# Attention and two feed-forward layers on one core: one program for both layers, and a first batch with scores a tile ahead

**Profiler page.** The page is one execution under the profiler, slowest core; times in us unless marked ns, Lnnn a source line. Parts: engine busy times, 40 slices in busy tenths (PEclk is TensorE's granted clock), DMA queues, the critical chain, the costliest instruction groups (busy, mean ns, idle before and its releaser), DMA issues. The chain is left out here.

```text
span 1229.6 us, 21330 instructions
## 1 busy us (share of the span) xinstructions
PE 1123.3 (91%) x7472; PEld 1049.8 (85%) x7472; DVE 803.6 (65%) x2014; ACT 645.3 (52%) x1205; POOL 593.1 (48%) x642
## 2 busy tenths in 40 slices
PE   4777769999999999999999999769999999999997
PEld 3655669999999999999999999669898888989896
DVE  5777777676767766767640102457787878777785
ACT  3555556655656565656553334545454555555453
POOL 4555467867686767776754444412221222222121
PEclk9888889999999999999999999979999999999999
DMA  4332342212231212211111203510100001010000
GB/s 120 106 98 85 85 126 55 57 48 57 57 86 33 73 38 69 72 52 54 28 28 35 70 1 94 181 52 1 52 0 19 32 0 51 0 51 0 26 0 26
DMA packets 72899, 65.04 MB, mean 53 GB/s; under 512 B 25456, under 2 KB 58224, under 8 KB 72816
## 3 DMA queue, kind: packets, MB, share of 16 engines
q1 hardware_dynamic: 68064, 59.27, 16.9%
q10 hardware_dynamic: 4752, 4.72, 1.1%
HBM read 49.81 MB, written 14.16 MB: 52 GB/s over the span
## 5 line engine op out<-in xcount | busy, mean ns | idle before, releaser
L106 PE MATMUL hidden<-x_hi,w_hi 128*128 128x256 f32 (+1 forms) x960 | 292.8, 305 | 22.6 <-DVE x_lo L886 18.0
L107 PE MATMUL hidden<-x_lo,w_hi 128*128 128x256 f32 (+1 forms) x960 | 292.3, 304 | 0.0
L108 PE MATMUL hidden<-x_hi,w_lo 128*128 128x256 f32 (+1 forms) x960 | 291.7, 304 | 0.0
L835 POOL TENSOR_TENSOR g_lo<-g,g_hi 128x384 fp32r<-128x384 f32 x96 | 97.9, 1020 | 323.5 <-ACT g_hi L844 323.5
L106 PEld LDWEIGHTS hidden<-x_hi,w_hi 128*128 128x128 f32 x960 | 181.5, 189 | 27.0 <-DVE x_lo L886 18.2
L541 DVE TENSOR_SCALAR_CACHE_REDUCE s_neg<-scores 128x576 f32<-128x576 f32 x144 | 108.2, 751 | 127.2 <-PE scores L655 127.1
L107 PEld LDWEIGHTS hidden<-x_lo,w_hi 128*128 128x128 f32 x960 | 181.3, 189 | 3.3
L463 ACT ACTIVATE probs<-s_neg,neg_top 128x576 f32<-128x576 f32 x144 | 111.9, 777 | 133.5 <-DVE s_neg L541 133.5
L108 PEld LDWEIGHTS hidden<-x_hi,w_lo 128*128 128x128 f32 x960 | 181.6, 189 | 0.0
L387 POOL TENSOR_SCALAR probs<-probs,inv_sum,flat 128x576 f32<-128x576 f32 x144 | 126.5, 879 | 81.2 <-DVE inv_sum L563 80.8
L106 PE MATMUL acc<-g_hi,w_hi 128*128 128x256 f32 x576 | 162.2, 282 | 0.2 <-POOL g_lo L405 0.2
(11 more groups left out here) (75 smaller groups left out, 2440.7 us busy)
## 6 DMA issues: line engine op xcount, KB each, us to landing
k_raw<-kT SPq DMA_DIRECT2D x64, 144.0 KB, 2.8
q_raw<-qT SPq DMA_DIRECT2D x64, 144.0 KB, 2.9
x_raw<-x SPq DMA_DIRECT2D x9, 512.0 KB, 4.6
x<-y ACTq DMA_DIRECT2D x9, 512.0 KB, 3.0
x_raw<-x SPq DMA_DIRECT2D x6, 768.0 KB, 5.4
out<-y SPq DMA_DIRECT2D x6, 768.0 KB, 3.9
v_raw<-v SPq DMA_DIRECT2D x32, 128.0 KB, 2.4
probs<-w_in SPq DMA_DIRECT2D x16, 256.0 KB, 2.8
```

Source lines behind the costliest of these rows:

```text
L106: pe.matmul(out, a_hi, b_hi, start=first, stop=False, **flags)
L107: pe.matmul(out, a_hi, b_lo, start=False, stop=False, **flags)
L108: return pe.matmul(out, a_lo, b_hi, start=False, stop=last, **flags)
L835: pool.tensor_tensor(g_lo[:, f % GRING, :], g[:, f % 2, :], g_hi[:, f % GRING, :].bitcast(F32), ALU.subtract).then_inc(g_split, 1)
```

**Starting point.**

| | before |
|---|---|
| median of 3 runs | 1229.35 us (1227.58 to 1229.71) |
| the profiled execution: its own time, its span | 1231.35 us, 1229.6 us |
| TensorE busy | 1123.3 us (91%) |
| VectorE busy | 803.6 us (65%) |
| ScalarE busy | 645.3 us (52%) |
| GpSimd busy | 593.1 us (48%) |

**Task.**

```python
# q, k, v: (4, 8, 576, 64), tau = 0.02
scale = 1.0 / np.sqrt(q.shape[-1])
scores = scale * np.matmul(q, k.transpose(0, 1, 3, 2))
thresh = np.max(scores, axis=-1, keepdims=True) - tau
scores = np.where(scores >= thresh, scores, -1000000000.0)
scores = scores - np.max(scores, axis=-1, keepdims=True)
attn = np.exp(scores)
attn = attn / (np.sum(attn, axis=-1, keepdims=True) + 1e-09)
x = np.matmul(attn, v)            # then as (2304 tokens, 512)
# first layer, w_in (512, 2048), w_out (2048, 512)
h = x @ w_in
r = np.maximum(h, 0.0)
x1 = (r * r) @ w_out
# second layer, same shapes
h = x1 @ w2_in
sp = np.where(h > 20.0, h, np.log1p(np.exp(np.minimum(h, 20.0))))
out = (h * np.tanh(sp)) @ w2_out
```

**Modification.** Four things are changed at once.

- Both layers are in one program; the second layer's steps are slots of the same schedule, its blocks follow each other without a drain, its accumulators rotate over four banks, and its output is stored in thirds.
- In the first batch the scores of tile s+1 are computed in slot s, in two pairs of banks in turn (the second pair is the first layer's accumulators); the mask reads the scores from PSUM; VectorE's order in a slot is the row minimum of tile s, then the mask of tile s-1. The scores are issued behind the layers' products in later slots too.
- The chunks of the first batch are weighed in two parts, over two slots, into two output banks in turn, from two buffers.
- The first layer's input is loaded and split by pairs of heads (128 rows), at different slots, and the layer starts one slot earlier. The first head's queries come over another queue, and its low keys are made on VectorE.

```diff
-BEGIN = [41, 59, 77, 95, 113, 131, 148, 164, 180]
+BEGIN = [40, 58, 76, 94, 112, 130, 147, 163, 179]
 BESIDE = 6
 STEP_AT = {BEGIN[b] + f + (f // 8 if b < BESIDE else 0): (b, f) for b in range(NB1) for f in range(FT)}
-SLOTS = BEGIN[-1] + FT + LAG2 + 1
 TB = 384
 NB = TOK // TB
+TT = TB // P
 LEAD = 3
 HRING = 4
 GRING = 4
+BEGIN2 = BEGIN[-1] + FT
+SLOTS = BEGIN2 + NB * FT + LEAD + 1
...
+def weighing_at(s):
+    c = chunk_ended(s - LAG)
+    if c is not None:
+        return c, range(2 if c < WHOLE_CHUNKS - 2 else QT)
+    c = chunk_ended(s - LAG - 1)
+    if c is not None and c < WHOLE_CHUNKS - 2:
+        return c, range(2, QT)
+    return None
+def chunk_weighed(s):
+    w = weighing_at(s)
+    return w[0] if w is not None and w[1][-1] == QT - 1 else None
...
+        def scores_of(n):
+            return both_acc if n < WHOLE_TILES and n % 2 else scores
+        def outs_of(c):
+            return hidden if c < WHOLE_CHUNKS and c % 2 else outs
+        hidden2 = [scores[:, 0, 0:TB], scores[:, 1, 0:TB], pT[:, 0:TB], pT[:, 512:512 + TB]]
+        banks = [outs[:, :], hidden[:, :], acc[0], acc[1]]
+        def acc2(b, t):
+            return banks[(TT * b + t) % 4]
...
+        SPLIT_AT = {BEGIN[b] - 2 * (DT - t) + 1: (b, t) for b in range(NB1) for t in range(DT)}
+        LOAD_AT = {(b, t): s - 3 for s, (b, t) in SPLIT_AT.items()}
         READ_AT = {BEGIN[b + 1] + (0 if b + 1 < BESIDE else 1): b for b in range(NB1 - 1)}
-        READ_AT[BEGIN[-1] + FT + 1] = NB1 - 1
+        READ_AT[BEGIN[-1] + FT + 2] = NB1 - 1
+        SPLIT2_AT = {BEGIN2 + FT * (b - 1) + 5 + t: (b, t) for b in range(NB) for t in range(DT)}
+        READ2_AT = {BEGIN2 + FT * (b + 1) + LEAD: b for b in range(NB)}
...
+            def load_x1(b):
+                sp.wait_ge(y_stored, 16 * -(-(b + 1) * TB // TB1))
+                if b > 0:
+                    sp.wait_ge(x1_split, DT * b)
+                sp.dma_start(x1_raw[:, :, :],
+                             x1.rearrange("(t p) n -> p t n", p=P)[:, :, b * TB:(b + 1) * TB]
+                             ).then_inc(x1_loaded, 16)
+            def store_out(b):
+                for t in range(TT):
+                    if t == 1:
+                        sp.wait_ge(acc2_read_dve, b + 1)
+                    else:
+                        sp.wait_ge(acc2_read_act, 2 * b + (1 if t == 0 else 2))
+                    rows = slice(b * TB + t * P, b * TB + (t + 1) * P)
+                    sp.dma_start(out[rows, :], y2[:, t, :]).then_inc(out_stored, 16)
+            def load_x(b, t, done):
                 for parity in range(2):
-                    sp.wait_ge(stored[parity], stored_up_to(chunks_before(b), parity))
+                    sp.wait_ge(stored[parity], stored_up_to(done, parity))
                 if b > 0:
-                    sp.wait_ge(x_split, DT * b)
-                sp.dma_start(x_raw[:, :, :],
-                             x0.rearrange("(t p) n -> p t n", p=P)[:, :, b * TB1:(b + 1) * TB1]
-                             ).then_inc(x_loaded, 16)
+                    sp.wait_ge(x_split, DT * (b - 1) + t + 1)
+                sp.dma_start(x_raw[:, t, :], x0[t * P:(t + 1) * P, b * TB1:(b + 1) * TB1]
+                             ).then_inc(x_loaded[t], 16)
...
+                while x_due and LOAD_AT[x_due[0]] <= s and chunks_before(*x_due[0]) <= done:
+                    load_x(*x_due.pop(0), done)
...
+            def low_second(k):
+                pool.wait_ge(g2_high, k + 1)
+                pool.tensor_tensor(g2_lo[:, k % GRING, :], g2[:, k % 2, :], g2_hi[:, k % GRING, :].bitcast(F32),
+                                   ALU.subtract).then_inc(g2_split, 1)
...
+            def whole_probs(n):
+                p, j = n // PER, n % PER
+                c = 4 * p + (0, 0, 1, 1, 1, 2, 2, 3, 3)[j]
+                at = (0, P, 0, P, 2 * P, 0, P, 0, P)[j]
+                act.wait_ge(pT_ready, n + 1)
+                if c >= 2:
+                    act.wait_ge(out_ready, c - 1)
+                if j == MIXED:
+                    copy(pt_whole[1][:, :, at:at + HD], pT_tile[:, :, 0:HD])
+                    act.wait_ge(out_ready, c)
+                    copy(pt_whole[0][:, :, at:at + HD], pT_tile[:, :, HD:P]).then_inc(pT_high, 1)
+                else:
+                    copy(pt_whole[c % 2][:, :, at:at + P], pT_tile).then_inc(pT_high, 1)
...
+            def exponential_of(k):
+                act.wait_ge(capped_ready, k + 1)
+                act.activation(capped[:, k % 2, :], capped[:, k % 2, :], ACT.Exp).then_inc(e_ready, 1)
+            def high_second(k):
+                act.wait_ge(g2_ready, k + 1)
+                if k >= GRING:
+                    act.wait_ge(g2_used, k + 1 - GRING)
+                copy(g2_hi[:, k % GRING, :], g2[:, k % 2, :]).then_inc(g2_high, 1)
+            def invert_denominator(k):
+                if k == 0:
+                    act.wait_ge(two_ready, 1)
+                act.wait_ge(num_ready, k + 1)
+                act.activation(inv[:, k % 2, :], num[:, k % 2, :], ACT.Ln, bias=two[:, 0:1]).then_inc(log_ready, 1)
+                act.wait_ge(log_ready, k + 1)
+                act.activation(inv[:, k % 2, :], inv[:, k % 2, :], ACT.Exp, scale=-1.0).then_inc(inv_den_ready, 1)
...
+            def threshold(n):
+                t = n % PRING
                 dve.wait_ge(top_ready, n + 1)
-                dve.tensor_scalar(thresh[:, t:t + 1], neg_top[:, t:t + 1], tau1[:, 0:1], None, ALU.add
-                                  ).then_inc(thresh_ready, 1)
+                if n < WHOLE_TILES:
+                    dve.tensor_scalar(thresh[:, t:t + 1], neg_top[:, t:t + 1], tau1[:, 0:1], -1.0 / SCALE,
+                                      ALU.add, ALU.mult).then_inc(thresh_ready, 1)
+                else:
+                    dve.tensor_scalar(thresh[:, t:t + 1], neg_top[:, t:t + 1], tau1[:, 0:1], None, ALU.add
+                                      ).then_inc(thresh_ready, 1)
             def mask(n):
                 t = n % PRING
                 dve.wait_ge(exp_ready, n + 1)
                 dve.wait_ge(thresh_ready, n + 1)
+                if n < WHOLE_TILES:
+                    e = probs[:, t, :].rearrange("p (c k) -> p c k", c=2)
+                    dve.scalar_tensor_tensor(out=e, in0=scores_of(n)[:, :, 0:HALF], scalar=thresh[:, t:t + 1],
+                                             in1=e, op0=ALU.is_ge, op1=ALU.mult,
+                                             accum_out=row_sum[:, t:t + 1]).then_inc(masked, 1)
+                    return
...
+            def cap(k):
+                dve.wait_ge(hidden2_ready, k + 1)
+                dve.tensor_scalar(capped[:, k % 2, :], hidden2[k % HRING], 20.0, None, ALU.min
+                                  ).then_inc(capped_ready, 1)
+            def numerator(k):
+                dve.wait_ge(e_ready, k + 1)
+                e = capped[:, k % 2, :]
+                dve.scalar_tensor_tensor(out=num[:, k % 2, :], in0=e, scalar=2.0, in1=e, op0=ALU.add, op1=ALU.mult
+                                         ).then_inc(num_ready, 1)
+                dve.wait_ge(num_ready, k + 1)
+                dve.tensor_tensor(h_num[:, k % 2, :], hidden2[k % HRING], num[:, k % 2, :], ALU.mult
+                                  ).then_inc(h_num_ready, 1)
+            def finish(k):
+                r = k % 2
+                dve.wait_ge(inv_den_ready, k + 1)
+                dve.scalar_tensor_tensor(out=ratio[:, r, :], in0=num[:, r, :], scalar=2.0, in1=inv[:, r, :],
+                                         op0=ALU.add, op1=ALU.mult).then_inc(ratio_ready, 1)
+                dve.wait_ge(ratio_ready, k + 1)
+                dve.scalar_tensor_tensor(out=ratio[:, r, :], in0=ratio[:, r, :], scalar=2.0, in1=inv[:, r, :],
+                                         op0=ALU.subtract, op1=ALU.mult).then_inc(newton_ready, 1)
+                dve.wait_ge(newton_ready, k + 1)
+                if k >= 2:
+                    dve.wait_ge(g2_split, k - 1)
+                dve.scalar_tensor_tensor(out=g2[:, r, :], in0=ratio[:, r, :], scalar=-1.0, in1=h_num[:, r, :],
+                                         op0=ALU.mult, op1=ALU.mult).then_inc(g2_ready, 1)
...
-                if 0 <= s - 1 < TILES:
-                    mask(s - 1)
-                    invert(s - 1)
                 if s < TILES:
                     row_tops(s)
                 c = chunk_weighed(s - 1)
                 if c is not None:
                     sum_rows(c)
+                if 0 <= s - 1 < TILES:
+                    mask(s - 1)
+                if s < TILES:
+                    threshold(s)
+                if 0 <= s - 1 < TILES:
+                    invert(s - 1)
...
+                k = second_step_at(s)
+                if k is not None:
+                    cap(k)
+                if second_step_at(s - 1) is not None:
+                    finish(second_step_at(s - 1))
+                if k is not None:
+                    numerator(k)
...
-                if n > 0:
```

(147 more changed lines are left out.)

375 lines of the change are left out of this document (116 added, 259 removed).

**Effect.** Faster: a run takes 3.5% less time than it did.

| | before | after |
|---|---|---|
| median of 4 runs each | 1229.14 us | 1186.66 us (1182.92 to 1188.08) |
| ratio, 95% interval | | 0.9652 (0.9627 to 0.9676) |
| the profiled execution: its own time, its span | 1231.35 us, 1229.6 us | 1182.92 us, 1181.1 us |
| TensorE, VectorE busy | 1123.3, 803.6 us | 1114.6, 776.3 us |
| ScalarE, GpSimd busy | 645.3, 593.1 us | 641.5, 569.3 us |

The kernel is 42.5 us faster. The profiled execution is the fastest of the four; another trace of the same kernel, taken later beside the experiments, has a span of 1185.6 us, and the difference lies in the first batch alone.

What follows compares the result with a forecast made beforehand. It took VectorE's 113 us as the first batch's floor and a nearly full TensorE in the first layer's stretch; 1229 - 27 - 15 - 10 - 1 - 3 = 1173 us, range 1150 to 1198.

Steps and rivals of the forecast that it cites:

- its 27: First batch, 10 to 165 us: 155 us becomes 128, with the exponential running beside the mask; minus 27 us.
- its 3: First layer's stretch: TensorE nearly full, its work the same; finer input loads and scores a slot ahead give 2 or 3 us.
- 15 us between the layers: Between the layers: one program removes TensorE's 18.0 us stand for x1's first split, leaving 3 us; minus 15.
- 11 for block ends and last store: Second layer: overlapping blocks give back about 10 us, the smaller last store 1 us.
- 113 us of VectorE's work as a floor: First batch: VectorE's work stays, so its 113 us bound the stretch from below.
- some 15 us for waits: First batch: added to VectorE's floor, above all for the batch's end, where attention output is stored and reloaded in line.
- the new order on VectorE: First batch: mask of tile s-1 goes behind row minimum of tile s, so the 0.78 us exponential runs beside it.
- A way to end slower: Slots with both works: one fixed order makes ScalarE and VectorE wait, 0.6 us in each of 104; 1235 us; slower 0.03.

**Why the prediction held for the whole and missed the parts.**

The forecast was 1173 us, 1150 to 1198, faster with 0.95; it is 1186.7. Direction and range held, the range with some luck. The gain is 42.5 us where 56 were forecast, and two large misses partly cancel: the first batch gave 15 to 19 us less than its 27, the first layer's stretch some 11 us more than its 3. The last block ends gave 4 us less. (In what follows, the mask sets the exponentials of scores under the threshold to zero; a high part is a number rounded on ScalarE, and its low part is what the rounding leaves over.)

**The main cause of the measured gain is the one program for both layers.** With the second layer put back as a program of its own the kernel took 1206.1 us instead of 1185.7, and TensorE stood 17.7 us between the layers and 8.0 us at the block ends again. The forecast had 15 us between the layers and 11 for block ends and last store; the traces give 15.7 and 7.4. The first term was right, the second was put half again too high: the last block still drains and stores in line (TensorE's wait of 1.1 us for low parts is still there once), and the rate inside a block, 0.196 us a matmul, is the same.

**The first batch gave 8 to 12 us where 27 were forecast.** This is the term that was mis-sized, and the step that failed is its sum: 113 us of VectorE's work as a floor, and some 15 us for waits. From 10 to 158 us VectorE worked 94 us and waited 54. Neither number is near the forecast's, and the waits are the larger miss. The sum had two errors.

- It leaves out that the mask now reads PSUM, which puts this at nothing. It is not nothing: the mask now holds the pair of banks, so that mask, scores and row minimum follow each other in a loop of 2.39 us a tile where nothing delays it, which any delay of VectorE lengthens. TensorE stood 37.2 us for the mask in the first batch. With the mask from SBUF, as before the change, and all else changed, the kernel took 1155.7 us instead of 1185.7: 30.0 us, more than the whole miss. In that kernel the first layer starts at 130.9 us, 39 us earlier than before the change, where the forecast had 27.
- It added waits without reading VectorE's own. Before the change VectorE stood 21.5 us in this stretch for ScalarE's high parts of the weights, and the change leaves that as it is (20.6 us). With the low parts made one slot later the kernel took 1166.2 us, 19.5 less.

The first of these two lines was in the trace before the change (VectorE's waits from 10 to 158 us):

```profile
DVE w_lo L585 <- ACT w_hi L430: 21.5, 13, 2.5
DVE probs L552 <- ACT probs L463: 11.3, 26, 0.6
```

**The reason given for the first batch was wrong too.** The forecast let the gain come from the new order on VectorE, with the exponential, 0.78 us, running beside the mask. The second line above is what VectorE had waited for exponentials: 11.3 us, all that this overlap could save on VectorE. With the old order put back in the first batch the kernel took 1178.2 us, 7.5 us less: the changed kernel has no such wait left, and the order still cost more than it saved. VectorE waits 13.1 us for exponentials then, but 17 us less for TensorE's scores. A step that the forecast does not name at all, the weighing over two slots, is worth more than the batch gave: with each chunk weighed in one slot the kernel took 1198.4 us, 12.7 more, and the first layer started 3 us later than before the change. The two pairs of score banks, the two output banks and the two buffers were not tried alone, and the granted clock of the stretch rose from 0.87 to 0.92 (0.90 in the second trace), so how the 8 to 12 us divide stays open.

**The first layer's stretch gave 13.6 us where 2 or 3 were forecast.** The forecast saw a TensorE nearly full and counted little on its idle share. It was busy 192.1 of 200 us from 300 to 500 us, and it is busy 197.9 of 200 now. TensorE's waits from 170 to 757 us before the change, of which the first is for the low parts of the transposed tile, the second stands in front of the weighing, and the third is for the layer's input:

```profile
PE pT L665 <- DVE pt_lo L568: 11.4, 12, 2.2
PE outs L690 <- issue: 8.4, 12, 1.0
PE hidden L106 <- DVE x_lo L596: 4.2, 3, 1.8
```

and in the changed kernel:

```profile
PE pT L932 <- DVE pt_lo L776: 4.9, 12, 0.4
PE hidden L130 <- DVE x_lo L803: 1.6, 2, 0.8
```

The 2.6 us by which the waits for the input shrank are about what the forecast had for finer loads and scores together; the other two waits are what was missed. VectorE's order has little part in them; with the old one from tile 36 on, and the scores still a slot ahead, the kernel took 1189.6 us, 3.9 more, and the wait for the low parts was 0.5 us. What is left as their cause is the scores a slot ahead, which let VectorE begin its slot at once; that is argued by exclusion.

**A way to end slower exists, of the size that was named but by another mechanism.** The forecast had 0.6 us lost in each of 104 slots with both works, through ScalarE waiting for the input's reload and VectorE for the banks. With the scores put back into their own slot, in front of the layer's products, the kernel took 1246.1 us: 0.59 us lost in each of 103 slots, and slower than before the change. But there TensorE waited, 48.4 us for the low parts of the transposed tile; that the sizes agree is chance. The new order of VectorE needs the scores a slot ahead; the scores a slot ahead do not need the new order.

The mask from PSUM has one merit, and it explains a part of VectorE's shorter busy time in the first batch (107.25 us from 10 to 158 us before, 93.69 after). Before the change, a mask beside GpSimd's work on the weights took more than twice its time:

```profile
27.46 1.78 POOL L392 TENSOR_TENSOR w_lo<-w_stage,w_hi 128x512 fp32r<-128x512 f32 x1 [2.06 <-ACT w_hi L430]
28.02 1.84 DVE L552 SCALAR_TENSOR_TENSOR probs<-s_neg,thresh,probs 128x576 f32<-128x576 f32 x1
```

After it, with one input from PSUM, it did not:

```profile
67.82 1.77 POOL L510 TENSOR_TENSOR w_lo<-rg,w_hi 128x512 fp32r<-128x512 f32 x1
69.06 0.82 DVE L754 SCALAR_TENSOR_TENSOR probs<-scores,thresh,probs 128x576 f32<-128x576 f32 x1
```

The masks of 10 to 140 us took 39.3 us for 34 before (1.16 us each) and 28.6 us for 35 after (0.82 each). Not all of that is PSUM's doing: with the mask from SBUF in the new schedule it was 0.945 us, so over half of the difference came from the schedule, in which masks and such work meet less (one mask of 1.8 us, against eleven from 10 to 140 us before). The Trainium skill, "SBUF — State Buffer", section "SBUF: two separate sides", says that a VectorE operation with two SBUF inputs and a GpSimd operation that reads SBUF lock each other out, the later one waiting; the 1.84 and 0.82 us agree with that. Where the mask came first, the trace does not show the lock: with the mask from SBUF, four masks of 0.81 us each began 0.06 or 0.07 us ahead of the subtraction, and it took 1.87 us each time, where waiting for the mask would have made it about 2.5, an estimate from 1.77 and 0.81 (GpSimd's recorded spans are rough). Whatever the faster mask saved on VectorE, holding the banks for it cost 30.0 us net.

**What to carry to other kernels.**

When an operation is moved to read PSUM directly, count how long it now holds its banks and who writes them next: here a read that was faster by an eighth (0.82 against 0.945 us) closed a loop between VectorE and TensorE and cost 30 us. Before a stretch's busy time is called its floor, read the waits of the engine that is to be the floor; 21 us of them were in the trace before the change and were left alone. An order within a slot is good or bad only together with where its inputs are made: with the row minimum first, moving the scores back into their own slot cost 60 us, while with the scores a slot ahead the choice of order was a matter of 4 us behind the first batch and of 7.5 us, the other way, within it.

**What was not expected of the hardware.**

Only how much longer VectorE takes beside GpSimd: a mask of 576 columns took 0.81 us alone, 0.82 us from PSUM, and 1.8 us from SBUF when it began within a subtraction of 1.6 to 1.8 us on GpSimd (eight masks from 10 to 100 us before the change, 1.81 to 1.96 us each; seven beside the subtraction of the weights, the first beside that of the queries).
